# Feed forward in token tiles of 512 with a last one of 256, and one rounded copy of x instead of two

**Trace summary.** The page is one execution under the profiler, slowest core; times in us unless marked ns, Lnnn a source line. Parts: engine busy times, 40 slices in busy tenths (PEclk is TensorE's granted clock), DMA queues, the critical chain, the costliest instruction groups (busy, mean ns, idle before and its releaser), DMA issues.

```text
span 1247.4 us, 20668 instructions
## 1 busy us (share of the span) xinstructions
PE 1224.6 (98%) x7661; PEld 1182.5 (95%) x7661; DVE 751.9 (60%) x1575; ACT 614.2 (49%) x1462; POOL 276.3 (22%) x240
## 2 busy tenths in 40 slices
PE   7999999999999999989999999999999999999998
PEld 6999999999999999889999999999999999999998
DVE  5999999999999999844444444444452232322221
ACT  5988899889988999822222222222221111111111
POOL 3133333333333333479000000000580000000000
PEclk9999999999999999999999999999999999999999
DMA  3565665666666664443100000000230000000000
GB/s 95 96 113 113 115 114 115 115 115 115 115 115 115 112 116 80 81 114 122 33 1 1 1 1 1 1 1 1 68 102 1 1 26 26 1 26 26 1 26 26
DMA packets 124610, 76.26 MB, mean 61 GB/s; under 512 B 62560, under 2 KB 111712, under 8 KB 124512
## 3 DMA queue, kind: packets, MB, share of 16 engines
q1 hardware_dynamic: 124512, 74.94, 29.4%
HBM read 47.71 MB, written 4.79 MB: 42 GB/s over the span
## 4 chain that ended last, share of the span: by engine, by line
PE 90%; DVE 3%; POOL 2%; ACT 2%; DMA 1%; SPq 1%; issue 1%; DVEq 0%; POOLq 0%; ACTq 0%
PE hid L900 32%; PE acc L928 15%; PE values L519 11%; PE trans L437 10%; PE scores L502 6%; PE scores L503 6%; PE acc L960 6%; DVE neg_max_parts L649 1%; PE trans L457 1%; PE trans L447 1%; POOL w_slots L872 1%; DVE pT_lo L663 1%; DMA q_raw<-in_moe_w_out 1%; ACT pT_hi L559 0%; ACT probs L568 0%
## 5 line engine op out<-in xcount | busy, mean ns | idle before, releaser
L649 DVE TENSOR_REDUCE neg_max_parts<-scores 128x1 f32<-128x384 f32 x432 | 227.3, 551 | 10.1 <-PE scores L503 5.8
L663 DVE TENSOR_TENSOR pT_lo<-trans,pT_hi 128x384 fp32r<-128x384 f32 x432 | 225.9, 547 | 4.1 <-ACT pT_hi L559 2.8
L559 ACT ACTIVATE pT_hi<-trans 128x384 fp32r<-128x384 f32 x432 | 206.4, 495 | 41.4 <-PE trans L437 35.8
L568 ACT ACTIVATE probs<-scores,neg_max 128x768 f32<-128x768 f32 (+1 forms) x288 | 212.9, 744 | 6.0 <-DVE neg_max L656 5.0
L437 PE MATMUL trans<-ident,probs 128*128 128x128 f32 x1296 | 200.9, 275 | 4.8 <-DVE pT_lo L663 2.3
L502 PE MATMUL scores<-kT,qT 128*128 128x384 f32 x480 | 182.1, 379 | 1.7 <-ACT probs L568 1.1
L437 PEld LDWEIGHTS trans<-ident,probs 128*128 128x128 f32 x1296 | 155.8, 140 | 20.4 <-DVE pT_lo L663 8.9
L900 PE MATMUL hid<-qT,w_slots 128*128 128x384 f32 x936 | 172.5, 338 | 2.6 <-POOL w_slots L872 2.6
L900 PEld LDWEIGHTS hid<-qT,w_slots 128*128 128x128 f32 x936 | 164.3, 189 | 3.8 <-POOL w_slots L872 2.9
L900 PE MATMUL hid<-x_hi,w_slots 128*128 128x384 f32 x624 | 167.6, 335 | 0.0
L503 PE MATMUL scores<-kT,qT 128*128 128x384 f32 x480 | 162.3, 338 | 0.0
(11 more groups left out here) (99 smaller groups left out, 1781.0 us busy)
## 6 DMA issues: line engine op xcount, KB each, us to landing
kT<-k_split SPq DMA_DIRECT2D x60, 288.0 KB, 5.5
k_raw<-in_k SPq DMA_DIRECT2D x32, 288.0 KB, 6.4
v_raw<-in_v SPq DMA_DIRECT2D x32, 288.0 KB
q_raw<-in_q SPq DMA_DIRECT2D x32, 256.0 KB, 3.3
k_split<-value_all SPq DMA_DIRECT2D x64, 72.0 KB, 2.8
out<-X SPq DMA_DIRECT2D x18, 256.0 KB, 2.8
q_raw<-in_moe_w_out SPq DMA_DIRECT2D x14, 256.0 KB, 3.1
k_raw<-in_moe_w SPq DMA_DIRECT2D x12, 256.0 KB, 3.2
```

Source lines behind the costliest of these rows:

```text
L559: act.activation(*tile_places(pT[0], src, s % TILES, g), ACT.Copy).then_inc(p_hi_done, 1)
L568: act.activation(probs[:, par, :].rearrange("p (n k) -> p n k", n=GROUPS)[:, ns[0]:ns[-1] + 1], scores[:, bank:bank + len(ns), 0:SB], ACT. ...
L649: dve.tensor_reduce(neg_max_parts[:, par, n:n + 1], scores[:, score_banks(s)[n], 0:SB], AX_X, ALU.max, negate=True).then_inc(parts_done, 1)
L663: dve.tensor_tensor(*tile_places(pT[1], src, s % TILES, g), hi.bitcast(F32), ALU.subtract).then_inc(p_lo_done, 1)
```

**Timings so far.**

| what | value |
|---|---|
| median of 3 runs | 1249.55 us (1247.94 to 1249.88) |
| the profiled execution's own time | 1249.17 us, its span 1247.4 us |
| TensorE busy | 1224.6 us, 98% of the span, 7661 matmuls |
| VectorE, ScalarE, GpSimd busy | 751.9, 614.2, 276.3 us |
| TensorE's share of the chain that ended last | 90% |
| first matmul of the first feed forward | at 533.82 us |
| first matmul of the second feed forward | at 942.65 us |

**Computes.**

```python
# attention: q, k, v are (4, 8, 1152, 64) float32; q is averaged over pairs of rows
attn = softmax(q_pool @ k.T / sqrt(64)); x = (attn @ v) as (2304, 512)
# first feed forward: w_in (512, 2048), w_out (2048, 512)
h = x @ w_in
g = where(h >= 1, h, where(h <= -1, 0, (h + 1) ** 2 / 4))
y = g @ w_out
# second feed forward: w1, w2, w3 (512, 768), w_out (768, 512)
h = maximum(maximum(y @ w1, y @ w2), y @ w3)
out = h @ w_out
```

**Patch.** A tile is 512 tokens (NT = 512); the last, the fifth, has 256. First products of both feed forwards and the second product of the first move 512 or 256 columns where they moved 384; each weight block is passed through five tiles and no longer six. The second product of the second feed forward has the same matmuls as before. There is one buffer for the rounded halves of x: the next tile is split at the end of a tile, in two pieces of two k blocks each, the high part on ScalarE (it was on VectorE) and the rest on VectorE, once the last first product of the tile is done. The first half of the first tile of the second feed forward is split earlier, beside the last, narrow tile. The last units of a tile are multiplied before the next tile's first product. `w_slots`, `x` and `g` are laid out anew. The loops, the waits and both engines' programs follow from this:

```diff
@@
-    NT = 384
+    NT = 512
@@
-    own_slots = sb("w_slots", [P, C1 - 3, 2, 2 * HALF_W], F32R)
+    own_slots = sb("w_slots", [P, C1 - 2, 2, 2 * HALF_W], F32R)
@@
+    x_hi = q_area[:, 0:X_SIZE].rearrange("p (k n) -> p k n", k=KC)
+    x_lo = q_area[:, X_SIZE:2 * X_SIZE].rearrange("p (k n) -> p k n", k=KC)
@@
+    def pieces(n):
+        tile = n % TILES1
+        if n == TILES1:
+            return [(ALL, LEFT), (FIRST_K, in_buffer(TILES1 - 1)), (LAST_K, in_buffer(TILES1 - 1))]
+        return [(FIRST_K, in_buffer(tile)), (LAST_K, in_buffer(tile))]
@@ first_product
         for k in range(KC):
+            if first and k == 0:
+                pe.wait_ge(x_ready, piece_count(n, len(pieces(n)) - 2))
+            if first and k == KC // 2:
+                pe.wait_ge(x_ready, piece_count(n, len(pieces(n)) - 1))
             for part, x in ((0, x_hi), (0, x_lo), (1, x_hi)):
-                last = pe.matmul(out_bank, weight(slot, part, half, k), x[par][:, k, :],
+                last = pe.matmul(out_bank, weight(slot, part, half, k), x[:, k, cols],
@@ pe_program
+        for tile in range(TILES1):
+            for f in range(C1):
+                hidden1(pe, tile, f)
+                if f >= LAG1:
+                    second1(tile, f - LAG1)
+            for f in range(C1 - LAG1, C1):
+                second1(tile, f)
+        for tile in range(TILES1):
+            for f in range(C2):
+                hidden2(tile, f)
+                if f >= LAG2:
+                    second2(tile, f - LAG2)
+            for f in range(C2 - LAG2, C2):
+                second2(tile, f)
@@ act_program
+        for tile in range(TILES1):
+            for f in range(C1):
+                square(tile, f)
+                if tile == TILES1 - 1 and f == C1 // 2:
+                    x_high(act, TILES1, 0)
+            act.wait_ge(*first_hidden_done(tile + 1))
+            last = len(pieces(tile + 1))
+            for piece in range(last - 2, last):
+                if tile + 1 < TILES1:
+                    act.wait_ge(*ends["scaled"]((KC - 1) * 4 + (tokens(tile + 1).stop - 1) // (TOK // 4) + 1))
+                x_high(act, tile + 1, piece)
+            keep_y(tile)
+        for tile in range(TILES1):
+            for f in range(C2):
+                gate_copy(tile, f)
+                more = f == C2 - 1 and tile + 1 < TILES1
+                if more:
+                    act.wait_ge(*first_hidden_done(TILES1 + tile + 1))
+                    x_high(act, TILES1 + tile + 1, 0)
+                gate_high(tile, f)
+                if more:
+                    x_high(act, TILES1 + tile + 1, 1)
+            keep_out(tile)
```

More of the change, by code:

```diff
@@ L763, in feed_forward_phase @@
     KC = DM // P
-    NT = 384
-    TILES1 = TOK // NT
-    SUBS = NT // P
+    NT = 512
+    TILES1 = -(-TOK // NT)
     C1, C2 = F1 // P, F2 // P
@@ L771, in feed_forward_phase @@
     LAG1, LAG2 = 2, 1
-    assert TILES1 % 2 == 0 and C1 % 4 == 0 and C2 % 2 == 0 and UNITS2 <= C1 and DM == HALF_W == 512
+    assert TOK % NT == NT // 2 and C1 % 4 == 0 and C2 % 2 == 0 and UNITS2 <= C1 and DM == HALF_W == 512
     x_tiles = X[:].rearrange("p (k s) -> p k s", k=KC)
@@ L779, in sb, with width, tokens, in_buffer @@
         return memory.enter_context(nc.sbuf_tensor(name, shape, dt))
+    def width(tile):
+        return min(NT, TOK - tile * NT)
+    def tokens(tile):
+        return slice(tile * NT, tile * NT + width(tile))
+    def in_buffer(tile):
+        return slice(NT - width(tile), NT)
     SLOT = 4 * HALF_W
@@ L786, in feed_forward_phase @@
     X_SIZE = KC * NT
-    own_slots = sb("w_slots", [P, C1 - 3, 2, 2 * HALF_W], F32R)
-    w_slots = [area.rearrange("p (a n) -> p a n", a=2)
-               for area in (k_area[:, SLOT:2 * SLOT], q_area[:, 2 * X_SIZE:2 * X_SIZE + SLOT])
+    own_slots = sb("w_slots", [P, C1 - 2, 2, 2 * HALF_W], F32R)
+    w_slots = [k_area[:, SLOT:2 * SLOT].rearrange("p (a n) -> p a n", a=2), own_slots[:, 11]
                ] + [own_slots[:, n] for n in range(6)
                ] + [k_area[:, 0:SLOT].rearrange("p (a n) -> p a n", a=2)
-               ] + [own_slots[:, n] for n in range(6, C1 - 3)]
+               ] + [own_slots[:, n] for n in (6, 7, 8, 9, 10, 12, 13)]
     w_raw = [shared[name][:, 0:2 * HALF_W] for name in ("k_raw", "q_raw")]
[L795 to L798, removed]
+    x_hi = q_area[:, 0:X_SIZE].rearrange("p (k n) -> p k n", k=KC)
+    x_lo = q_area[:, X_SIZE:2 * X_SIZE].rearrange("p (k n) -> p k n", k=KC)
     rise = sb("rise", [P, NT])
     excess = sb("excess", [P, NT])
-    own_g = sb("own_g", [P, 3, NT], F32R)
-    g_hi = [k_area[:, 2 * SLOT:2 * SLOT + NT], own_g[:, 0]]
-    g_lo = [own_g[:, 1], own_g[:, 2]]
+    own_g = sb("own_g", [P, NT], F32R)
+    g_hi = [k_area[:, 2 * SLOT:2 * SLOT + NT], q_area[:, 2 * X_SIZE:2 * X_SIZE + NT]]
+    g_lo = [q_area[:, 2 * X_SIZE + NT:2 * X_SIZE + 2 * NT], own_g[:]]
     halves = shared["halves"]
@@ L827, in feed_forward_phase, with piece_count, x_source, first_hidden_done @@
     TOTAL1 = TILES1 * C1
+    ALL = slice(0, KC)
+    FIRST_K, LAST_K = slice(0, KC // 2), slice(KC // 2, KC)
+    LEFT = slice(0, NT // 2)
+    def pieces(n):
[3 more added lines that the diff above has]
+        return [(FIRST_K, in_buffer(tile)), (LAST_K, in_buffer(tile))]
+    def piece_count(n, piece):
+        return sum(len(pieces(m)) for m in range(n)) + piece + 1
+    def x_source(n, piece):
+        tile = n % TILES1
+        k, cols = pieces(n)[piece]
+        at = tile * NT - in_buffer(tile).start
+        return x_tiles[:, k, at + cols.start:at + cols.stop]
+    def first_hidden_done(n):
+        return (hid_done, n * C1) if n <= TILES1 else (hid2_done, (n - TILES1) * C2 * GATES)
     EARLY, EARLY_LOADS = 8, 8
@@ L857, in sp_program @@
         for m in range(0, TILES1):
-            for sub, (kept, count) in enumerate(((out_act_done, m * 2 + 1), (out_dve_done, m + 1),
-                                                 (out_act_done, m * 2 + 2))):
-                sp.wait_ge(kept, count)
+            for sub in range(width(m) // P):
+                kept = (out_act_done, out_dve_done)[sub % 2]
+                sp.wait_ge(kept, m * NT // P // 2 + sub // 2 + 1)
                 sp.sem_inc(passed, 1)
@@ L863, in sp_program @@
                 sp.dma_start(dst, x_tiles[:, :, bass.ds(m * NT + sub * P, P)]).then_inc(stored, 16)
-        sp.wait_ge(stored, 16 * SUBS * TILES1)
+        sp.wait_ge(stored, 16 * (TOK // P))
     def split_weights(pool, n, slot):
@@ L894, in weight, with first_product @@
         return w_slots[slot][:, part, at:at + P]
-    def first_product(pe, out_bank, slot, half, par, done):
+    def first_product(pe, out_bank, slot, half, n, done, first):
+        cols = in_buffer(n % TILES1)
         for k in range(KC):
+            if first and k == 0:
+                pe.wait_ge(x_ready, piece_count(n, len(pieces(n)) - 2))
+            if first and k == KC // 2:
+                pe.wait_ge(x_ready, piece_count(n, len(pieces(n)) - 1))
             for part, x in ((0, x_hi), (0, x_lo), (1, x_hi)):
-                last = pe.matmul(out_bank, weight(slot, part, half, k), x[par][:, k, :],
+                last = pe.matmul(out_bank, weight(slot, part, half, k), x[:, k, cols],
                                  start=(k == 0 and part == 0 and x is x_hi),
@@ L903, in first_product, with hidden1 @@
         last.then_inc(done, 1)
-    def hidden1(pe, tile, f, par):
+    def hidden1(pe, tile, f):
         idx = tile * C1 + f
@@ L908, in hidden1 @@
             pe.wait_ge(*ends["exp_done"])
-        if f == 0:
-            pe.wait_ge(x_ready, tile + 1)
         pe.wait_ge(w_ready, f + 1)
-        if not isinstance(idx, int) or idx >= 4:
+        if idx >= 4:
             pe.wait_ge(g_ready, idx - 3)
-        first_product(pe, hid[:, f % 4, 0:NT], f, 0, par, hid_done)
+        first_product(pe, hid[:, f % 4, 0:width(tile)], f, 0, tile, hid_done, f == 0)
     def pe_program(pe):
@@ L920, in second1 @@
             pe.wait_ge(g_ready, idx + 1)
-            if isinstance(idx, int) and idx == 0:
+            if idx == 0:
                 pe.wait_ge(*ends["values_kept"])
@@ L927, in second1, with hidden2 @@
                 for n, (part, g) in enumerate(((0, g_hi), (0, g_lo), (1, g_hi))):
-                    last = pe.matmul(acc[:, m, 0:NT], weight(f, part, 1, m), g[f % 2],
+                    last = pe.matmul(acc[:, m, 0:width(tile)], weight(f, part, 1, m), g[f % 2][:, 0:width(tile)],
                                      start=(f == 0 and n == 0), stop=(f == C1 - 1 and n == 2))
             last.then_inc(chunk_done, 1)
-        def hidden2(tile, f, par):
+        def hidden2(tile, f):
             idx = tile * C2 + f
-            if f == 0:
-                pe.wait_ge(x_ready, tile + (TILES1 + 1))
             for j, free in enumerate((gate_copied, max1_done, g_ready)):
                 pe.wait_ge(w_ready, C1 + 2 * f + j // 2 + 1)
-                if isinstance(idx, int) and idx == 0:
+                if idx == 0:
```

(168 more changed lines are left out.)

**After the run.** Change in run time: -0.43%.

| | before | changed |
|---|---|---|
| median of 5 runs | 1249.83 us | 1243.94 us |
| lowest to highest | 1247.94 to 1250.94 us | 1241.86 to 1244.72 us |

The ratio is 0.9957, with a 95% interval of 0.9946 to 0.9969, so some 5.9 us (3.9 to 6.7) are gone. The profiled execution took 1244.40 us, its span is 1242.7 us.

The account below looks back on a forecast made before the run. The prediction took TensorE to bound both feed forwards. Pace -1 us, removed waits -3.4 us and new tile-end waits +2 us summed to -2.4 us, so 1247.2 us, range 1240 to 1255.

Parts of the forecast that it names:

- The wait for weights: First tile: TensorE's 2.6 us wait on GpSimd's weights should go, since a unit of 512 tokens takes a third longer.
- The pace of the matmuls: Both feed forwards: 2400 matmuls of 512 columns and 600 of 256 replace 3600 of 384; taken as -1 us.
- two sums of +2.6 and -4.6 us: Pace over 600 weight blocks: +2.6 us with 232 ns for 512 columns, -4.6 us with 229 ns from the 288-384 line.
- The waits at the tile ends of the first feed forward: First feed forward: the 0.8 us wait on y goes; its tile ends have 5.5 us or more of matmuls as cover.
- The new waits at the tile ends of the second feed forward: Second feed forward: 2.8 us of matmuls must cover up to 3.6 us; 0.3 to 0.8 us at four ends, some 2 us.
- The side on which it could have ended slower: 512 columns keep 232 ns, 256 have a floor near 132 ns, narrow tile's VectorE/ScalarE chain adds a little: about 1259 us.

**Why the forecast had the direction and less than half of the gain.**

The forecast was 1247.2 us, a gain of 2.4 us; the kernel took 1243.94 us against 1249.83, a gain of 5.9 us, inside the range of 1240 to 1255.

**The main cause.** The changed kernel is faster because TensorE no longer waits for weights in the first tile. A unit is one of the 16 parts of the hidden width. For 512 tokens it keeps TensorE busy for 5.6 us where for 384 it took 4.2, so at the eighth unit TensorE arrives at 566.14 us, 4.4 us behind the weights, and no longer 2.6 us ahead of them. That is worth the wait and the lower clock behind it, 2.6 + 1.8 = 4.4 us in the traces. The old kernel with only this wait taken away (in the first tile the later units take the first seven units' weights again) reached the same ratio as the change, 0.9957; the changed kernel with a wait of 3.4 us put back, 6.4 us with the clock loss behind it, lost everything, at 0.9996. The new loops with tiles of 384 tokens kept the wait, at 4.5 us, and stood at 0.9996 as well: whether the wait is there goes by the width, through the demand for weights. The weights themselves came no earlier, 561.8 against 561.65 us. They were late because one load of raw weights took 8.7 us and kept GpSimd idle for 4.7 us; a quicker load would by an estimate have removed the wait too, which was not tried.

**The wait for weights.** That it would go because a wider unit takes a third longer was right; the forecast did not say how much later that brings TensorE, which was 7.0 us. Its size was the step that failed: the sum counted the 2.6 us that the list of waits shows. The granted clock behind it fell to 0.50, and the next 24 matmuls took 6.00 us instead of 4.19. This 1.8 us is no wait and stands in no list of waits; the clock's column would have shown it, with 0.91 over the 18 us behind the wait.

**The pace of the matmuls.** From nine matmuls of 512 columns at 232 ns and nine of 288 at 132 ns the forecast took 232 ns or 229 ns for 512 columns and 118 ns for 256, and put the whole term at -1 us, between its two sums of +2.6 and -4.6 us. The run shows 233 and 118 ns. By the section "Wait — 56ns, not 53.3ns?" of the Trainium skill's page "TensorE: Matmul & The Clock Gate", matmuls back to back start at columns over 2.4 GHz plus about 2.5 ns, which would be 216 ns for 512 columns; here it was 233 ns, and the measured pace decides. For 384 columns the forecast took 173.6 ns from one window with 288 records in 50 us. That was too low for the first feed forward: a tile's 384 matmuls took 67.2 us of busy time, 175 ns each. A pass over the weights fewer saves hardly anything: one block costs 4 x 233 + 118 = 1050 ns in the new tiles and 6 x 174 to 6 x 175, 1044 to 1050 ns, in the old ones. The first feed forward took 402.9 us against six such tiles, 401 us at the new loops' pace and 403 us at the old ones', and the first products of the second took 226.2 us against 225.9. The forecast's -1 us for this term was thus between 0 and +2 us.

**The waits at the tile ends of the first feed forward**, where TensorE waited for VectorE to move the result y out of `acc`, were put at the 0.8 us of the list. Without them, in the new loops at 384 tokens, a tile took 66.8 us instead of 67.4, up to 3 us over five ends. The 0.16 us of one wait is only part of what an end costs: behind it a block of 12 matmuls took 2.34 us in the chain instead of 2.09. How much of the 0.6 us is this and how much the other order of the blocks was not tried. Pace and these waits together are surer than each alone: beside the 4.4 us of wait and clock the first feed forward gained 1.6 us, where the forecast had 1.8 us for both feed forwards.

**The new waits at the tile ends of the second feed forward.** The forecast had 0.3 to 0.8 us in each of four ends, 2 us in all. The trace shows 0.2 us in three, none ahead of the narrow tile. A stalled end still took 0.45 us more than the 2.80 us of its block, so the three cost 1.4 us. The second products, which the forecast left as they were because their matmuls are the same, took 1.0 us more: 2.79 to 2.80 us for 12, 233 ns each, where nine took 2.04 to 2.12 us, 231 ns each on average. Why is not shown. With the 0.3 us of the first products this makes the 2.7 us by which the second feed forward grew.

**The start**, which the forecast left out, gave 0.9 us: TensorE no longer waits 0.75 us ahead of its first product. The profile names no releaser for that wait; in the kernel before it ended as the rest of the first tile's x was done, which the changed kernel hands over in two pieces. The gain counts only because the wait for weights went as well. In the new loops with 384 tokens an earlier start went straight into that wait, which grew from 2.6 to 4.5 us.

So the direction rests on the wait for weights, which the forecast had right; that the total lay only 3.3 us off owes something to luck, as 1.8 and 0.9 us of gain were missed on one side and a pace that gains nothing and 1.0 us of slower second products on the other.

**The side on which it could have ended slower**, a floor for 256 columns near 132 ns and a narrow tile held up by VectorE and ScalarE, did not come: 118 ns, and no wait of TensorE is listed in the narrow tile.

**Open.** The experiments tell the wait with its clock loss from the rest, but their intervals are some 2 us to either side; the smaller terms rest on single traces, compared block by block. Why the old loops ran 384 columns at 175 ns in the first feed forward and the new ones at 174 was not tried.

**What to carry to other kernels.**

When the engine that bounds a kernel waits once for data, find out first what made them late: here GpSimd was quick enough (3.5 us a unit against a demand of 4.2 us), and a single load of 8.7 us held it up. As long as the data come at a fixed time, everything saved ahead of that point is lost in the wait, and a slower demand, here through wider tiles, removes it without any faster producer. Price a wait of TensorE with the granted clock of the windows right behind it, since the loss there can be as large as the wait. Take a pace from whole tiles on the chain, not from one window, and expect little from fewer and wider matmuls where the pace grows with the columns, as from 118 ns for 256 to 233 ns for 512 here.

**What the runs showed of the hardware that was not expected.**

- One wait of TensorE of 2.6 us, behind windows with a granted clock of 1.00 from 31 us on, was followed by a granted clock of 0.50; the loss was 1.8 us. Waits of 3.4 and 4.5 us lost 3.0 and 2.9 us. A wait of 1.6 us near 530 us, in the changed kernel, was not followed by a lower clock: the windows from there to 580 us show 1.00.
- The pace of these matmuls, each with its own weights, exceeds columns over 2.4 GHz by 12 ns at 256 and 288 columns, 14 ns at 384 and 20 ns at 512: 118, 132, 174 and 233 ns.
- A stall that the list of waits gives as 0.2 us lengthened its block by 0.45 us, three times in the one trace.
- One load of 256 KB took 8.7 us where the median was 3.1 us, while the DMA engines moved 19 GB/s; it came at the same place in both kernels.
